# Results of fifteen of sixteen tiles turned by a 16-bit DMA transpose in place of TensorE

## The edit

For tiles 0 to 14 the TensorE transposes of the result go away, and with them the copies from PSUM to `o_tile`. POOL copies `z_main` and `z_tail`, seen as 16-bit words, into `z_halves`, with the low words and the high words of the fp32 values in blocks of their own (three copies, after its subtractions of steps 7, 8 and 9). SP starts one 16-bit DMA transpose of all twelve 128x128 blocks from `z_halves` to `o_halves`. ACT writes the words back into fp32 places of `o_tile` in four copies, at steps 13, 14 and 15 (two at 15). The loop of SP is written out. The last tile is turned on TensorE as before.

```diff
...
 F32 = mybir.dt.float32
 F32R = mybir.dt.float32r
+U16 = mybir.dt.uint16
 ALU = mybir.AluOpType
 ACT = mybir.ActivationFunctionType
 AX_X = mybir.AxisListType.X
...
         z_main = sb("z_main", [P, cols])
         z_tail = sb("z_tail", [P, cols // 2])
         o_tile = sb("o_tile", [P, tile_rows, d_model])
+        z_halves = sb("z_halves", [P, 2 * blocks, P], U16)
+        o_halves = sb("o_halves", [P, 2 * blocks, P], U16)
         pool_taps = [g_full[:, 2 * i:2 * i + 2, :].rearrange("p s c -> p (s c)")[:, 0:tile_rows * d_model]
...
         y_ready = sem("y_ready")
         z_copied = sem("z_copied")
         z_summed = sem("z_summed")
-        z_turned = sem("z_turned")
+        z_split = sem("z_split")
+        o_turned = sem("o_turned")
         o_ready = sem("o_ready")
         o_stored = sem("o_stored")
...
             sp.dma_start(x_tile[:, :, :], x_rows[:, 2 * tile_rows - halo:3 * tile_rows, :]).then_inc(x_loaded, 16)
             load_chunk(6)
             load_chunk(7)
-            with sp.Fori(0, tiles - 3) as t:
-                load_gen(t + 3)
-                sp.wait_ge(att, (t + 2) * ATT_OPS + ATT_X)
-                sp.dma_start(x_tile[:, :, :],
-                             x_rows[:, bass.ds((t + 3) * tile_rows - halo, halo + tile_rows), :]).then_inc(x_loaded, 16)
-                sp.wait_ge(o_ready, 2 * (t + 1))
-                sp.dma_start(out_rows[:, bass.ds(t * tile_rows, tile_rows), :], o_tile[:, :, :]).then_inc(o_stored, 16)
-            for t in range(tiles - 3, tiles):
-                sp.wait_ge(o_ready, 2 * (t + 1) + (1 if t == tiles - 1 else 0))
+            for t in range(tiles - 1):
+                if t < tiles - 3:
+                    load_gen(t + 3)
+                    sp.wait_ge(att, (t + 2) * ATT_OPS + ATT_X)
+                    sp.dma_start(x_tile[:, :, :],
+                                 x_rows[:, (t + 3) * tile_rows - halo:(t + 4) * tile_rows, :]).then_inc(x_loaded, 16)
+                sp.wait_ge(z_split, 3 * (t + 1))
+                sp.dma_start_transpose(o_halves[:, :, :], z_halves[:, :, :].rearrange("p b k -> p (b k)")
+                                       ).then_inc(o_turned, 16)
+                sp.wait_ge(o_ready, 4 * (t + 1))
                 sp.dma_start(out_rows[:, t * tile_rows:(t + 1) * tile_rows, :], o_tile[:, :, :]).then_inc(o_stored, 16)
+            sp.wait_ge(o_ready, 4 * (tiles - 1) + 3)
+            sp.dma_start(out_rows[:, (tiles - 1) * tile_rows:, :], o_tile[:, :, :]).then_inc(o_stored, 16)
             sp.wait_ge(o_stored, 16 * tiles)
...
                 if not (isinstance(t, int) and t == 1):
                     pe.wait_ge(y_summed, t)
-            def z_ready_to_turn(t):
-                pe.wait_ge(z_copied, 2 * (t + 1))
-                pe.wait_ge(z_summed, 2 * (t + 1))
             def x_turns(t, n):
                 return {10: (None, None, lambda: x_ready_to_turn(t), lambda: turn_begin(x_block, 0)),
                         12: (lambda: turn_half_done(n), lambda: turn_end(x_block, 0, x_turned), None, None)}.get
-            def z_turns(t, n):
-                return {8: (lambda: z_ready_to_turn(t), lambda: turn_begin(z_block, 1),
-                            lambda: turn_half_done(n), lambda: turn_end(z_block, 1, z_turned))}.get
             def warm(half, bank, n, weight, moving):
                 return nc.tensor.matmul(bank[:, 0:n], weight[half], moving[half], start=True, stop=True)
...
             def round_trip(t, chunk0):
                 c0 = steps + t * steps
-                phase(c0, 1, t, 1, 1, (0, 0, t + 1, 0), x_turns(t + 2, 2 * t + 1), chunk0)
+                phase(c0, 1, t, 1, 1, (0, 0, t + 1, 0), x_turns(t + 2, t + 1), chunk0)
                 if chunk0 is not None:
                     pe.wait_ge(stage_lo, 8 * chunks)
-                phase(c0 + steps // 2, 0, t + 2, 0, 0, (1, 1, t, 1), z_turns(t, 2 * t + 2))
+                phase(c0 + steps // 2, 0, t + 2, 0, 0, (1, 1, t, 1))
             round_trip(0, chunks)
             with pe.Fori(1, tiles - 2) as t:
...
             last_c = steps * (tiles - 1)
             last_q = pair * (tiles - 1)
             phase(last_c, 1, tiles - 2, 1, 1, (0, 0, tiles - 1, 0))
-            phase(last_c + steps // 2, 1, tiles - 1, 0, 0, (1, 1, tiles - 2, 1),
-                  z_turns(tiles - 2, 2 * (tiles - 2) + 1))
+            phase(last_c + steps // 2, 1, tiles - 1, 0, 0, (1, 1, tiles - 2, 1))
             end_c = last_c + steps
             finish_pair((end_c - 1, steps - 2, 1, 0, tiles - 1), (end_c - 3, steps - LAG - 2, 1, 0))
             for f in range(steps - LAG, steps - 2):
...
                             (feed_again[feed][tail:P, :], y_sum[:, :])][part]
                 nc.scalar.activation(dst, src, ACT.Copy).then_inc(y_hi_ready, 1)
-            def copy_z(phase_no, acc, part):
+            def copy_z(t, acc, part):
                 if part == 0:
-                    act.wait_ge(up_main, steps // 2 * phase_no)
+                    act.wait_ge(up_main, steps // 2 * (2 * t + 3))
+                    if not (isinstance(t, int) and t == 0):
+                        act.wait_ge(z_split, 3 * t)
                 src, dst = [(acc_tail[acc][tail:P, :], z_low), (acc_main[acc][:, :], z_main[:, :])][part]
                 nc.scalar.activation(dst, src, ACT.Copy).then_inc(z_copied, 1)
-            def copy_o(t, side, part):
+            def join_o(t, part):
                 if part == 0:
-                    act.wait_ge(z_turned, 2 * (t + 1))
+                    act.wait_ge(o_turned, 16 * (t + 1))
                     if not (isinstance(t, int) and t == 0):
                         act.wait_ge(o_stored, 16 * t)
-                    dst = o_tile[:, :, 0:P]
-                    src = turned[side].rearrange("p (j d) -> p j d", d=P)
+                h = part % 2
+                words = o_tile[:, :, :].rearrange("p r d -> p (r d)").bitcast(U16).rearrange(
+                    "p (r d h) -> p r d h", d=d_model, h=2)
+                if part < 2:
+                    dst = words[:, :, 0:P, h]
+                    src = o_halves[:, h * tile_rows:(h + 1) * tile_rows, :]
                 else:
-                    dst, src = tail_out(side)
+                    n = blocks - tile_rows
+                    dst = words[:, :, P:d_model, h].rearrange("p (u c) d -> p c u d", c=n)
+                    at = 2 * tile_rows + h * n
+                    src = o_halves[:, at:at + n, :].rearrange("p c (u d) -> p c u d", u=2)
                 nc.scalar.activation(dst, src, ACT.Copy).then_inc(o_ready, 1)
+            def join_at(t, f):
+                for part in {13: (0,), 14: (1,), 15: (2, 3)}.get(f, ()):
+                    join_o(t, part)
             def phase(q0, c0, tile1, side=None):
...
                     if f == 3 and more:
                         soften(t + 3)
                     if 5 <= f < 7:
-                        copy_z(2 * t + 3, 1, f - 5)
-                    if 9 <= f < 11:
-                        copy_o(t, 1, f - 9)
+                        copy_z(t, 1, f - 5)
+                    join_at(t, f)
                 phase(q0, q0c, None, during_l2)
                 phase(q0 + steps, q0c + steps // 2, t + 2, during_l1)
...
             def during_last(f):
                 if 5 <= f < 7:
-                    copy_z(phases - 1, 1, f - 5)
-                if 9 <= f < 11:
-                    copy_o(tiles - 2, 1, f - 9)
+                    copy_z(tiles - 2, 1, f - 5)
+                join_at(tiles - 2, f)
             phase(last_q, last_q // 2, None, during_last_but_one)
             phase(last_q + steps, last_q // 2 + steps // 2, None, during_last)
...
             act.wait_ge(last_tail, 1)
             nc.scalar.activation(z_low, acc_tail[0][tail:P, :], ACT.Copy).then_inc(last_low, 1)
             act.wait_ge(last_acc, 1)
+            act.wait_ge(z_split, 3 * (tiles - 1))
             for c in (slice(0, 3 * P), slice(3 * P, cols)):
                 nc.scalar.activation(z_main[:, c], acc_main[0][:, c], ACT.Copy).then_inc(last_copied, 1)
             act.wait_ge(last_main, 1)
...
+            def split_z(t, part):
+                if part < 2:
+                    dst = z_halves[:, part * tile_rows:(part + 1) * tile_rows, :].rearrange("p b k -> p (b k)")
+                    src = z_main[:, :].bitcast(U16).rearrange("p (c h) -> p h c", h=2)[:, part, :]
+                else:
+                    dst = z_halves[:, 2 * tile_rows:2 * blocks, :].rearrange("p (h b) k -> p h (b k)", h=2)
+                    src = z_tail[:, :].bitcast(U16).rearrange("p (c h) -> p h c", h=2)
+                nc.gpsimd.tensor_copy(dst, src).then_inc(z_split, 1)
+            def results_ready(t, f):
+                if f == 7:
+                    pool.wait_ge(z_copied, 2 * (t + 1))
+                    if not (isinstance(t, int) and t == 0):
+                        pool.wait_ge(o_turned, 16 * t)
+                if f == 9:
+                    pool.wait_ge(z_summed, 2 * (t + 1))
+            def results(t, f):
```

(14 more changed lines are left out.)

## What the kernel has to compute

```python
w = softmax(weight_gen)                                  # (2, 4096, 8 heads, 7 taps)
x = einsum('bshk,bskhg->bshg', w, unfold(x, 7))          # causal, zeros ahead; reshaped to (8192, 192)
h = x @ w_in;  x = where(h > 0, h, exp(min(h, 0)) - 1) @ w_out          # (192, 2048), (2048, 192)
h = x @ w_in2; y = (h * clip(h + 3, 0, 6) / 6) @ w_out2                 # (192, 2048), (2048, 192)
```

## Baseline

| | |
|---|---|
| time, median of 3 runs | 1183.36 us (1183.21 to 1183.54) |
| profiled execution, its own time | 1184.32 us |
| its span in the profile | 1182.8 us |
| granted TensorE clock over the span | 0.998 |
| PE busy (10162 matmuls) | 1168.9 us, 99% |
| DVE busy | 855.3 us, 72% |
| ACT busy | 751.6 us, 64% |
| POOL busy | 726.9 us, 61% |
| chain that ended last | PE 93%, POOL 3%, DVE 2%, ACT 1% |
| 16 DMA engines | 27 GB/s over the span |

### Its profile

One profiled execution on the slowest core, in us unless ns is written; L12 is line 12 of the kernel. 1 busy time (PEld: TensorE's weight loads), 2 busy tenths in 40 slices (PEclk: granted clock), 3 DMA queues, 4 the chain that ended last, 5 costly groups with the idle time before them and its releaser, 6 DMA issues.

```text
span 1182.8 us, 27618 instructions
## 1 busy us (share of the span) xinstructions
PE 1168.9 (99%) x10162; PEld 1081.9 (91%) x10162; DVE 855.3 (72%) x1199; ACT 751.6 (64%) x1299; POOL 726.9 (61%) x555
## 2 busy tenths in 40 slices
PE   7999999999999999999999999999999999999998
PEld 6877888899998998889899998999999999899997
DVE  6778586886868769587795868868687795876443
ACT  4876665657566576666656666565665756666564
POOL 7787666565655656556565655656556565565554
PEclk9999999999999999999999999999999999999999
DMA  7321001000010101000010000100001010000000
GB/s 195 104 67 35 1 18 35 18 33 0 17 33 17 33 0 41 10 17 33 11 40 0 17 33 17 33 0 17 33 17 33 0 47 3 13 0 14 2 1 28
DMA packets 15783, 31.62 MB, mean 27 GB/s; under 512 B 1550, under 2 KB 9868, under 8 KB 15752
## 3 DMA queue, kind: packets, MB, share of 16 engines
q1 hardware_dynamic: 15564, 30.90, 8.1%
q10 hardware_dynamic: 188, 0.29, 0.1%
HBM read 24.89 MB, written 6.29 MB: 26 GB/s over the span
## 4 chain that ended last, share of the span: by engine, by line
PE 93%; POOL 3%; DVE 2%; ACT 1%; DMA 0%; issue 0%; SPq 0%; DVEq 0%; ACTq 0%
PE h L376 30%; PE acc L428 20%; PE h L396 13%; PE acc L409 13%; PE acc L438 9%; PE acc L418 6%; POOL g_lo L1176 2%; PE acc L477 1%; PE acc L481 0%; POOL in_lo L1170 0%; ACT g_hi L712 0%; DMA x_tile<-in_x 0%; DVE g_full L1011 0%; DVE h L971 0%; POOL out_lo L1170 0%
## 5 line engine op out<-in xcount | busy, mean ns | idle before, releaser
L1176 POOL TENSOR_TENSOR g_lo<-g_full,g_hi 128x512 fp32r<-128x512 f32 x511 | 685.5, 1342 | 442.2 <-ACT g_hi L712 441.8
L712 ACT ACTIVATE g_hi<-g_full 128x512 fp32r<-128x512 f32 x512 | 322.7, 630 | 108.1 <-PE acc L438 100.3
L1015 DVE SCALAR_TENSOR_TENSOR g_full<-pre,h 128x512 f32<-128x512 f32 x256 | 174.2, 681 | 137.1 <-ACT pre L699 137.0
L1002 DVE TENSOR_SCALAR pre<-h 128x512 f32<-128x512 f32 x240 | 165.8, 691 | 143.0 <-PE h L396 141.8
L696 ACT ACTIVATE pre<-pre 128x512 f32<-128x512 f32 x240 | 151.9, 633 | 168.8 <-DVE pre L1002 166.8
L699 ACT ACTIVATE pre<-h 128x512 f32<-128x512 f32 x256 | 153.5, 600 | 128.9 <-PE h L396 125.8
L376 PE MATMUL h<-feed_hi,in_lo 64*128 64x512 f32 x512 | 204.3, 399 | 1.8 <-DVE g_full L1011 1.4
L396 PE MATMUL h<-feed_hi,in_lo 64*128 64x512 f32 x512 | 203.9, 398 | 0.0
L409 PE MATMUL acc<-g_lo,out_tail 64*128 64x512 f32 x508 | 200.2, 394 | 2.2 <-POOL g_lo L1176 2.2
L396 PE MATMUL h<-feed_tail,in_tail_hi 64*128 64x512 f32 x512 | 201.7, 394 | 0.0
L418 PE MATMUL acc<-g_lo,out_tail 64*128 64x512 f32 x508 | 201.5, 397 | 0.0
(11 more groups left out here) (132 smaller groups left out, 3294.1 us busy)
## 6 DMA issues: line engine op xcount, KB each, us to landing
x_tile<-in_x SPq DMA_DIRECT2D x14, 960.0 KB
result<-o_tile SPq DMA_DIRECT2D x16, 384.0 KB, 2.3
stage_out<-in_moe_w_out SPq DMA_DIRECT2D x8, 384.0 KB, 4.2
stage_in<-in_moe_w_in SPq DMA_DIRECT2D x8, 256.0 KB, 2.8
gen<-in_weight_gen SPq DMA_DIRECT2D x16, 112.0 KB, 2.3
stage_tail<-in_moe_w_in SPq DMA_DIRECT2D x16, 64.0 KB, 2.9
stage_tail<-in_moe_w_in SPq DMA_DIRECT2D x8, 128.0 KB, 3.5
x_tile<-in_x SPq DMA_DIRECT2D x1, 768.0 KB
```

Of the source, the lines that this page charges most:

```text
L712: nc.scalar.activation(g_hi[:, f % RING, :], g_full[:, f % RING, :], ACT.Copy).then_inc(hi_ready, 1)
L1002: nc.vector.tensor_scalar(pre[:, f % RING, :], h_bank[f % RING][:, :], 0.0, None, ALU.min).then_inc(min_ready, 1)
L1015: nc.vector.scalar_tensor_tensor(out=g_full[:, slot, :], in0=pre[:, slot, :], scalar=1.0, in1=h_bank[slot][:, :], op0=ALU.min, op1=ALU.mul ...
L1176: nc.gpsimd.tensor_tensor(g_lo[:, slot, :], g_full[:, slot, :], g_hi[:, slot, :].bitcast(F32), ALU.subtract).then_inc(lo_ready, 1)
```

## Measured

New time over old: 0.9945, so faster.

The changed kernel took 1176.93 us (median of 6 runs, 1176.01 to 1177.75) against 1183.49 us of the kernel before in the same series (1183.21 to 1184.6). The ratio is 0.9945, with a 95% interval of 0.9935 to 0.9954: 6.6 us less.

A forecast was written before the change was run, and what follows sets the result against it. The prediction took TensorE, busy for 99% of the span, to bound the kernel. Removing the transposes saves 7 us, all kept if the added POOL, ACT and DMA work fits its room: 1176.5 us, range 1174 to 1194.

The forecast's parts named there:

- The transposes cost 0.47 us a tile, 7 us in all: TensorE's stream: taking out a result's transposes saves 0.39 + 0.08 = 0.47 us, and 7 us for fifteen results.
- POOL's copies take 0.7 us and fit into its idle time: POOL: three added copies a tile, estimated at 0.7 us for a copy, within 1.19 us of idle time before step 9.
- ACT's copies are like the 0.58 us copy that they replace: ACT: four copies, like the replaced 0.58 us copy, fit into idle time such as the 0.77 us behind it.
- There are 4.9 us from words split to words turned, and the transpose, at twice the time of a plain transfer, just fits: DMA transpose: some 4.9 us of room before ACT's step 13; it may take twice a plain 384 KB transfer's 2.3 us.
- The strongest way to slower: Transpose 2.5 us beyond its room delays ACT; TensorE waits about 2 us a tile: about 1206 us; any slowdown over 0.2%: 0.35.

## Review

### Why the prediction was right

The main cause: TensorE set the time, and the change took 0.49 us a tile out of its stream. With the transposes of the results left out of the kernel before, and nothing in their place, the kernel took 1176.29 us, as the changed kernel did (1176.93 us); with the transposes put back beside the new path it took 1184.03 us, as the kernel before did (1183.49 us, and 1183.67 us in that series). So the gain is the removal, and the new work costs nothing that these runs resolve where it was put.

- *The transposes cost 0.47 us a tile, 7 us in all.* Right. The pair of steps that held them took 4.81 us before and 4.43 us after, and the pair behind it 4.50 and 4.43 us: 0.45 us. (The first pair does not hold all of them, as the prediction had it: three of the last batch start from 296.71 us on, in the second pair. The sum takes in both.) Over whole tiles the time fell from 71.66 to 71.16 us. Fifteen times 0.49 us is 7.4 us, and the medians differ by 6.6 us. Note that the sum came from the distance between matmuls and not from the busy time of the transposes: twelve of some 0.22 us each would be 2.6 us a tile, but they overlap with one another and with the matmuls.
- *POOL's copies take 0.7 us and fit into its idle time.* Right: 0.61 us, with 0.28 to 0.44 us of waiting left in front of the subtraction that follows. In twelve of the fifteen tiles one subtraction grew from 1.30 to some 1.54 us, which the prediction did not have; TensorE's matmuls waited as long for POOL's `g_lo` as before (2.3 us in the whole run, 2.2 before).
- *ACT's copies are like the 0.58 us copy that they replace.* Mis-sized: a join of 128x512 words took 0.78 us. That left 0.37 us of the 0.77 us idle behind the first join and none behind the second. It cost no time that shows: the join comes when its words have long landed, and POOL's subtraction behind it still ends 0.41 us before the matmul that reads it.
- *There are 4.9 us from words split to words turned, and the transpose, at twice the time of a plain transfer, just fits.* That it fits was right, but its time was a guess that no row of the kernel before could show, and it came out on the good side: it lands 3.2 us after its issue, and ACT reaches the join 1.1 us after that. Had it needed about 5 us (3.2 us, the 1.1 us, 0.37 us that ACT idles behind the join, and the 0.41 us that POOL is ahead of TensorE), it would still have been free; that is an estimate. The run with two transposes agrees: its words came 6.43 us after the first issue and it lost 1.24 us a tile, which leaves about 5.2 us that cost nothing.
- *The strongest way to slower: a late transpose stalls ACT, and through it TensorE.* The mechanism is real, though the change doesn't meet it. With the transpose done twice in a row, ACT waited about 2 us a tile (30.4 us in all, 2.08 us in the tile shown) and the kernel took 1195.33 us, 12 us slower than before. Its price was somewhat overstated: the prediction let 2.5 us of lateness reach TensorE as 2 us, so 0.5 us of it was lost on the way; here a wait of 2.08 us reached it as 1.24 us, so 0.84 us was lost (18.4 us in all against the changed kernel). By the same slack 2.5 us late would have cost about 1.7 us a tile, 25 us in place of 30, by estimate.

The Trainium skill, "Advanced Engine Details and Errata", section "X-Bar Transpose (TRN2)", holds that transposing DMAs are as fast as regular ones. Here 384 KB took 3.2 us turned, from SBUF to SBUF, and 2.5 us in a plain store to HBM, so the trace bears it out only roughly, and the two transfers differ in where they end; the measured 3.2 us decides.

### What to carry to other kernels

When one engine's stream sets the time, price what is to be taken off it by the distance between its instructions with and without the work, not by the work's busy time. Then follow the replacement through every engine that works in order: put each piece where that engine idles, and the piece that waits for a transfer last, so late that the transfer has landed. A late transfer costs what its wait leaves after the slack of every engine between it and the one that sets the time: here 2.08 us of waiting left 1.24 us.

### What the runs showed of the hardware

- The transpose of 384 KB occupied SP's queue for 1.41 us, where a plain store of as much takes 0.35 us there. It went in small packets: 23520 more than before under 512 B, 1568 for each tile, of 251 B on the mean (5.90 MB in all). The packets of SP's queue took 10.3% of the DMA engines' time in place of 8.1%, and no engine waited for the transposed words.
- Words of 16 bits in places 4 bytes apart cost ACT more than an fp32 copy: 0.78 us against 0.58 us for the 128x512 copy from PSUM that they replaced. Whether the type, the stride or the memory read makes the difference was not tried.
- Busy time of the weight loads tells little about cost: 1081.9 us before, 935.2 us in the changed kernel and 1105.5 us with the transposes just left out, though the last two have as many matmuls (9982) and times 0.6 us apart.
